# A recurrence and two dense layers: the second dense layer in three groups of 512 tokens, and a new order of the work at its start and at the kernel's front

**Profile.** One profiled execution on the slowest core, in us unless ns is written; L12 is line 12 of the kernel. 1 busy time (PEld: TensorE's weight loads), 2 busy tenths in 40 slices (PEclk: granted clock), 3 DMA queues, 4 the chain that ended last, 5 costly groups with the idle time before them and its releaser, 6 DMA issues.

```text
span 412.5 us, 10076 instructions
## 1 busy us (share of the span) xinstructions
PE 406.8 (99%) x3883; PEld 385.9 (94%) x3883; DVE 259.5 (63%) x534; ACT 278.0 (67%) x481; POOL 163.0 (40%) x130
## 2 busy tenths in 40 slices
PE   8998999999999999999999999999999999999997
PEld 5798999999999999999999999999989988998896
DVE  6687877695687759536366667866564465455460
ACT  5987557246426624622475798979779778887991
POOL 4478605223330422332078046550452254155243
PEclk9999999999999999999999999999999999999999
DMA  6994710440170049000422400000000000010001
GB/s 210 291 306 134 166 50 3 114 154 0 52 188 25 1 112 289 15 3 2 143 75 66 119 10 2 2 32 2 0 33 1 2 0 0 2 64 2 1 2 64
DMA packets 15827, 28.21 MB, mean 68 GB/s; under 512 B 2544, under 2 KB 8432, under 8 KB 15792
## 3 DMA queue, kind: packets, MB, share of 16 engines
q1 hardware_dynamic: 15404, 26.74, 21.9%
q10 hardware_dynamic: 388, 0.99, 0.7%
HBM read 25.73 MB, written 2.00 MB: 67 GB/s over the span
## 4 chain that ended last, share of the span: by engine, by line
PE 86%; ACT 6%; issue 3%; DVE 2%; POOL 1%; DMA 1%; ACTq 0%; DVEq 0%; POOLq 0%
PE bank L1240 41%; PE bank L1248 27%; PE bank L1493 10%; PE bank L1168 2%; PE bank L1183 2%; PE bank L1199 1%; ACT decay L546 1%; POOL act_lo L507 1%; PE bank L1209 1%; DMA qs<-q_t 1%; PE bank L1215 1%; PE bank L1469 1%; ACT soft L710 1%; ACT act_hi L725 0%; DVE top L807 0%
## 5 line engine op out<-in xcount | busy, mean ns | idle before, releaser
L507 POOL TENSOR_TENSOR act_lo<-hid,act_hi 128x512 fp32r<-128x512 f32 x48 | 66.0, 1407 | 96.4 <-ACT act_hi L725 96.4
L1240 PE MATMUL bank<-x_lo,wi_hi 128*128 128x256 f32 x330 | 88.6, 283 | 0.0
L1248 PE MATMUL bank<-wo_hi,act_hi 128*128 128x320 f32 x256 | 79.6, 311 | 1.0 <-DVE act_lo L231 1.0
L1248 PE MATMUL bank<-wo_hi,act_lo 128*128 128x320 f32 x256 | 79.1, 309 | 0.0
L1248 PE MATMUL bank<-wo_lo,act_hi 128*128 128x320 f32 x256 | 79.1, 309 | 0.0
L231 POOL TENSOR_TENSOR act_lo<-act,act_hi 128x512 fp32r<-128x512 f32 x28 | 36.2, 1293 | 102.7 <-ACT act_hi L573 102.7
L1240 PE MATMUL bank<-x_hi,wi_hi 128*128 128x256 f32 x220 | 64.5, 293 | 0.0
L1240 PEld LDWEIGHTS bank<-x_lo,wi_hi 128*128 128x128 f32 x330 | 63.1, 191 | 0.0
L1240 PE MATMUL bank<-x_hi,wi_lo 128*128 128x256 f32 x220 | 62.2, 283 | 0.0
L918 DVE TENSOR_TENSOR act<-bank,act 128x512 f32<-128x512 f32 x48 | 33.1, 690 | 44.0 <-ACT act L567 43.4
L567 ACT ACTIVATE act<-bank 128x512 f32<-128x512 f32 x48 | 28.7, 597 | 41.4 <-PE bank L1240 39.1
(11 more groups left out here) (154 smaller groups left out, 934.1 us busy)
## 6 DMA issues: line engine op xcount, KB each, us to landing
stage<-w_out SPq DMA_DIRECT2D x8, 640.0 KB, 4.6
decay<-neg_top_rows SPq DMA_DIRECT2D x8, 512.0 KB, 3.7
stage<-w_in SPq DMA_DIRECT2D x6, 512.0 KB, 6.9
ks<-k_t SPq DMA_DIRECT2D x12, 160.0 KB
kt<-k_tok SPq DMA_DIRECT2D x6, 320.0 KB, 6.9
out<-out_sb SPq DMA_DIRECT2D x12, 160.0 KB, 1.9
v<-v_tok SPq DMA_DIRECT2D x5, 328.0 KB, 6.3
qs<-q_t SPq DMA_DIRECT2D x10, 160.0 KB
```

Of the source, the lines that this page charges most:

```text
L507: pool.tensor_tensor(act2_lo[:, half, p, :], hid[:, p, :], act2_hi[:, half, p, :], ALU.subtract).then_inc(low2, 1)
L1240: last = pe.matmul(dst, w, x, start=(n == 0), stop=(n == len(parts) - 1))
L1248: last = pe.matmul(dst[b][:, 0:DM], a[:, t], w[:, j, :], start=(first and n == 0), stop=(last_tile and n == 2))
```

**Old kernel.**

- median of 3 runs: 414.29 us
- the profiled execution: its own time, its span: 414.31 us, 412.5 us
- TensorE matmuls busy: 406.8 us (99%)
- VectorE, ScalarE, GpSimd busy: 259.5 us (63%), 278.0 us (67%), 163.0 us (40%)
- granted TensorE clock, every slice: full
- the chain that ended last: 86% TensorE, 6% ScalarE, 3% issue, 2% VectorE
- matmuls of layers in (L1240) and out (L1248, L1493) in that chain: 41%, 27% and 10%

**Reference program.**

```python
# 2 batches x 8 heads, 768 steps, 40 features: a gated recurrence
for t in range(S):
    m_new = max(f[t] + m, i[t])
    C = exp(f[t] + m - m_new) * C + exp(i[t] - m_new) * outer(v[t], k[t])
    n = exp(f[t] + m - m_new) * n + exp(i[t] - m_new) * k[t]
    m = m_new
    y[t] = sigmoid(o[t]) * (C @ q[t]) / max(abs(n @ q[t]), 1)
x = y as (1536 tokens, 320)
# layer one, 320 -> 2048 -> 320
h = x @ w_in1;  x = (h - tanh(h)) @ w_out1
# layer two, 320 -> 2048 -> 320
h = x @ w_in2;  out = (h * tanh(log1p(exp(min(h, 20))))) @ w_out2
```

**Patch.** Layer two works on three groups of 512 tokens, so `in_wide` and `out_wide` serve all twelve units. The four blocks of the first group are turned together after step 3 of the last layer-one group (before: two blocks after step 4). Blocks 4 and 5 are turned inside the output phase of unit 0, blocks 6 to 11 one by one in the following ones. Layer one's results are kept with their last 64 features written twice, so the gathering copies on VectorE are gone and `keep` has four ScalarE copies instead of two. Unit 0's copies out of PSUM wait for all of layer one's highs instead of its last output sums. At the front, chunk 2's scans stand right behind the first state copies, and a few other operations change places.

```diff
@@ layer two's blocks @@
+    def turned_in(j):
+        if j == 1:
+            return (4, 0), (5, WB - 1)
+        return ((j + 4, 0),) if 1 < j < 8 else ()
@@ ScalarE: keep @@
             for b in range(NB):
-                last = act_.activation(x2[:, bass.ds(2 * g + b, 1), :].rearrange("p a n -> p (a n)"), acc[b][:, 0:DM],
-                                       ACT.Copy)
+                to = x2[:, bass.ds(2 * g + b, 1), :].rearrange("p a n -> p (a n)")
+                act_.activation(to[:, 0:DM], acc[b][:, 0:DM], ACT.Copy).then_inc(act_link, 1)
+                last = act_.activation(to[:, DM:3 * P], acc[b][:, 2 * P:DM], ACT.Copy)
             last.then_inc(kept, 1)
@@ ScalarE: first group of layer one @@
             tanh(0, 2)
             split_high(act_, 3)
-            split_high(act_, 4)
             high_part(0, 1)
             high_part(0, 2)
+            split_high(act_, 4)
@@ ScalarE: last group of layer one @@
-                if c is None and k == 5:
-                    for b in range(NB):
-                        x_high(y2_turned, score, b, b + 1, y2_high, early_hi)
+                if c is None and k in (4, 5):
+                    for turned in range(NB * (k - 4), NB * (k - 3)):
+                        wide_high(turned, first_turned[turned])
@@ ScalarE: front @@
         weights_from_rows(0, 1)
+        weights_from_rows(0, 2)
         weights_of(0, 0)
-        weights_from_rows(0, 2)
         weights_from_rows(0, 3)
...
         for b in range(NB):
+            x_high(y_turned, acc, b, b + 1, y_high)
             split_high(act_, 0, b)
-            x_high(y_turned, acc, b, b + 1, y_high)
@@ ScalarE: layer two @@
         exps(0, True)
         logs_and_tanhs(0, True)
         highs_of(0, 0, True)
         split_high(act_, 15)
-        x2_high(1)
-        exps(1)
-        logs_and_tanhs(1)
-        highs_of(1, 1, True)
...
+        for j in range(1, 12):
             exps(j)
-            logs_and_tanhs(j, False, WB + j if j < 8 else None)
...
+            logs_and_tanhs(j)
+            if j % PU == 0:
+                finish(j // PU - 1)
+            highs_of(j, j % 2, j == 1)
@@ VectorE: front @@
-        weigh_scores(0, 0)
-        weigh_scores(0, 1)
+        weigh_scores(0, 0, score, 3)
+        weigh_scores(0, 1, score, 3)
         dve.wait_ge(a_turned, 2)
-        split_top(1)
...
         for b in range(NB):
             mix(0, b, True)
+        split_top(1)
         for b in range(NB):
             x_low(acc, b, y_high, b + 1, x_ready)
         for b in range(NB):
             update_state(0, b, True)
+        scan_gates(2, 0)
         gate_columns(1, False, 1)
         split_low(dve, 1)
...
             residue(0, 1)
-            scan_gates(2, 0)
             residue(0, 2)
+            low_part(dve, 0, 1)
+            low_part(dve, 0, 2)
             weigh_scores(1, 2)
             weigh_scores(1, 3)
-            low_part(dve, 0, 1)
             mix(1, 0, False)
-            low_part(dve, 0, 2)
@@ VectorE: layer two @@
-        gather(1)
         clips(0, True)
-        dve.wait_ge(outs, RING + NP * G)
+        dve.wait_ge(highs, NP * G)
         for p in range(PU):
             copy_out(p)
         products(0)
...
+        for j in range(1, 12):
             clips(j)
...
+            for n, to in turned_in(j):
+                wide_low(n, hidden2[to])
             products(j)
@@ TensorE @@
+        def in_wide(j):
+            w, q = j // PU, j % PU
+            pe.wait_ge(x2_ready, (4, 4, 5, 7, 8, 9, 10, 11, 12, 12, 12, 12)[j])
             for p in range(PU):
+                if (j, p) == (2, PU - 1):
+                    pe.wait_ge(x2_ready, 6)
+                if w == 0:
+                    wait_split(pe, 8 + q, p // 2)
+                if j > 0:
+                    pe.wait_ge(copied2, PU * (j - 1) + p + 1)
+                project_in(hidden2[p][:, :], PU * q + p, wi2_hi, wi2_lo, wide_hi[w % 2],
+                           wide_lo[w % 2]).then_inc(in2_done, 1)
...
-                if c is None and k == 4:
-                    turn_first()
+                if c is None and k == 3:
+                    for turned in range(WB):
+                        turn_x2(turned, first_turned[turned])
...
+        def turn_ahead(j, n, p):
+            pe.wait_ge(copied2, PU * j + p + 1)
+            turn_x2(n, hidden2[p])
...
             for p in range(PU):
                 add_wide(j, p, range(WB)).then_inc(outs2, 1)
-                if ahead is not None and p == 0:
-                    turn_ahead(ahead)
+                if p < len(blocks):
+                    turn_ahead(j + 1, *blocks[p])
...
+        in_wide(1)
         pe.wait_ge(kept, 1 + G)
+        for j in range(1, 10):
+            out_wide(j - 1, turned_in(j))
+            in_wide(j + 1)
         in_wide(11)
```

More of the change, by code:

```diff
@@ L60, in build @@
     ident = place("ident", [P, P], F32)
+    low_half = place("low_half", [P, 1], F32)
+    x_hi = place("x_hi", [P, 3, GT], F32R)
+    x_lo = place("x_lo", [P, 3, GT], F32R)
+    front_at = at[0]
     causal = place("causal", [P, P], F32)
     ones = place("ones", [P, P], F32)
-    low_half = place("low_half", [P, 1], F32)
     ident_b = place("ident_b", [P, P], BF16)
@@ L69, in build @@
     top_parts = [place(f"top_parts{n}", [P, P], F32R) for n in range(2)]
-    x_hi = place("x_hi", [P, 3, GT], F32R)
-    x_lo = place("x_lo", [P, 3, GT], F32R)
+    cols = place("cols", [P, 96], F32)
     y = place("y", [P, NB, 3 * P], F32)
+    x_bytes = 3 * 2 * GT * 4
+    assert at[0] - front_at >= x_bytes
     stage = place("stage", [P, SLOTS, 3 * 512], F32)
-    x2 = place("x2", [P, 2 * G, DM], F32, at[0] - (SLOTS - 2) * 3 * 512 * 4)
-    assert 2 * G * DM <= (SLOTS - 2) * 3 * 512
+    x2 = place("x2", [P, 2 * G, 3 * P], F32, at[0] - (SLOTS - 2) * 3 * 512 * 4)
+    assert 2 * G * 3 * P <= (SLOTS - 2) * 3 * 512
     act_at = at[0]
@@ L134, in build @@
     assert 4 * PU * 2048 + WB * DM * 4 <= 2 * wo_size
[L135 to L140, removed]
+    tail = mix_at + 2 * wi_size
+    wide_hi = [place("wide0_hi", [P, 2, WB * L], F32R, tail),
+               place("wide1_hi", [P, 2, WB * L], F32R, act_at + RING * 2048)]
+    wide_lo = [place("wide0_lo", [P, 3, WB * L], F32R, front_at),
+               place("wide1_lo", [P, 3, WB * L], F32R, act_at + 2 * RING * 2048)]
+    masked = place("masked", [P, NB, L], F32R, tail + 2 * WB * L * 4)
+    assert tail + 2 * WB * L * 4 + NB * L * 4 <= nc.sbuf_usable_end
+    assert G == 6 and WB == PU and x_bytes == 3 * WB * L * 4 <= RING * 2048
     bank = [nc.alloc_psum_tensor(f"bank{n}", [P, 512], F32) for n in range(8)]
@@ L149, in build @@
     hidden2 = bank[4:8]
-    turn2 = bank[2:4]
+    first_turned = bank[4:8]
     wide_acc = bank[0:4]
@@ L212, in build @@
     last_sum, last_out = [s(f"last_sum{b}") for b in range(WB)], [s(f"last_out{b}") for b in range(WB)]
-    y2_ready, y2_turned, y2_high, x2_ready = s("y2_ready"), s("y2_turned"), s("y2_high"), s("x2_ready")
+    y2_turned, y2_high, x2_ready = s("y2_turned"), s("y2_high"), s("x2_ready")
+    low_begun = s("low_begun")
     dve_link = s("dve_link")
@@ L413, in _ @@
             load_weights(sp, n)
-        def store(g):
-            sp.wait_ge(final_ready, 2 * g + 2)
-            for b in range(NB):
-                sp.dma_start(out[bass.ds(g * L + b * CH * L, L), :], out_sb[:, b, :]).then_inc(stored, 16)
         def store_wide(w, i):
-            sp.dma_start(out[bass.ds((2 + 2 * w + i // NB) * L + i % NB * CH * L, L), :],
+            sp.dma_start(out[bass.ds((2 * w + i // NB) * L + i % NB * CH * L, L), :],
                          out_sb[:, i, :]).then_inc(stored, 16)
[L424 to L428, removed]
+        for w in range(2):
+            for i in range(WB):
+                sp.wait_ge(final_ready, WB * w + i + 1)
+                store_wide(w, i)
         for i in range(WB):
             sp.wait_ge(last_out[i], 1)
-            store_wide(1, i)
+            store_wide(2, i)
         sp.wait_ge(stored, 16 * NB * G)
@@ L553, in weights_of, with x_high, wide_high @@
             act_.activation(d, d, ACT.Exp).then_inc(weights, 1)
-        def x_high(turned, src, b, n, sem_out, to=x_hi):
+        def x_high(turned, src, b, n, sem_out):
             act_.wait_ge(turned, n)
-            act_.activation(to[:, 0:2, b * L:(b + 1) * L], src[b][:, 0:2 * P].rearrange("p (t n) -> p t n", t=2),
+            act_.activation(x_hi[:, 0:2, b * L:(b + 1) * L], src[b][:, 0:2 * P].rearrange("p (t n) -> p t n", t=2),
                             ACT.Copy).then_inc(act_link, 1)
-            act_.activation(to[:, 2, b * L:(b + 1) * L], src[b][:, 2 * P:3 * P], ACT.Copy,
+            act_.activation(x_hi[:, 2, b * L:(b + 1) * L], src[b][:, 2 * P:3 * P], ACT.Copy,
                             scale=low_half[:, 0:1]).then_inc(sem_out, 1)
+        def wide_high(n, src):
+            w, i = n // WB % 2, n % WB
+            cols_ = slice(i * L, (i + 1) * L)
+            act_.wait_ge(y2_turned, n + 1)
+            if n >= NB:
```

(161 more changed lines are left out.)

57 lines of the change are left out of this document (5 added, 52 removed).

**Predicted.** The prediction took TensorE, busy 99% of the span at full clock, to bound the kernel. It summed 414.3 + 1.5 (layer two) - 0.7 (front) to about 415.1 us, range 411.5 to 418.

**After the run.** The kernel now needs 0.64% more time.

The changed kernel took 416.82 us (median of 4 runs, 416.35 to 417.44); against the kernel before the ratio is 1.0064, 95% interval 1.0039 to 1.009, so it is slower by 0.4 to 0.9%. The forecast was 415.1 us. The profiled execution took 417.44 us, with a span of 415.6 us (before: 414.31 and 412.5).

What follows compares the result with a forecast made beforehand.

Steps and rivals of the forecast that it cites:

- 1.5 us for layer two: Layer two: 4.5 us of added waits, less 1.8 us saved and some 0.6 us, taken as about 1.5 us net loss.
- 0.7 us for the front: Front: chunk-2 scans leave the stretch with a 1.05 us TensorE wait but stand ahead of the first residue; 0.7 us gain.
- The gain that was named: Front: chunk-2 scans leave the stretch that made TensorE wait 1.05 us.
- 4.5 us of waits: Unit 0's output phase: about 1 us for the first lows, about 3.5 us for blocks 4 and 5 awaiting copies.
- 1.8 and 0.6 us saved: Layer two: 1.8 us from wide matmuls and returned idle; some 0.6 us from idle and transposes no longer in the way.
- The saving of the wide matmuls: Layer two's input phases: four blocks of 256-column matmuls become 512-column ones, 0.39 us saved each, 1.6 us in all.
- The 0.2 us of idle that was to come back: Layer two: copies no longer waiting for the last sums give back 0.2 us of TensorE idle.
- The other side: Second unit's copies come early, both waits vanish, front gains its full 1 us and more: 411 us; no separate chance given.

**Why the direction was right and the size was wrong.**

**What was forecast.** 414.3 us, plus 1.5 us for layer two, less 0.7 us for the front: 415.1 us, 0.8 us slower. Measured: 416.82 us, some 2.6 us slower (ratio 1.0064, 1.0039 to 1.009).

**The main cause: the front lost time where a gain was forecast.** The step that failed is "I take 0.7 us of gain" for the front, a sum with no term for the load of chunk 1's q and k and none for the clock. In the changed kernel TensorE stands idle for 2.47 us near 21 us, until q and k of chunk 1 have landed, and about 2 us later the granted clock is at half (1.2 instead of 2.4 GHz) for about 3.4 us; 32 input matmuls that took 3.97 us before took 5.39 us. The gain that was named did come: the 1.05 us wait near 33 us is gone, and layer one begins 0.46 us earlier. Even so the kernel was 1.85 us behind by the first turned block of chunk 1, near 50 us. In the profiled execution the miss is 2.3 us (the span grew by 3.1 us, not by 0.8): 1.85 us lost at the front in place of 0.7 gained, less 0.34 us that the middle gave back, plus 0.1 us of layer two. Of 15 runs of the changed kernel 13 show a fallen clock. The other two took 414.91 and 415.09 us, near the forecast, while the nine with a fall on the same chip have a median of 417.06 us, 2 us more; whether those two also waited for q and k is not known.

**What brings the wait.** The kernel before with the new order of the front alone waits 2.40 us at the same place (its time alone would not show it: ratio 1.0027, 0.9994 to 1.006). With the new places in memory alone it doesn't wait there at all. Counted from the issue of q's load to its use, the two traces with the old order have 10.0 and 9.9 us, and those with the new order 12.1 us alone and 11.3 and 11.6 us in the changed kernel. So in these traces the order brings the wait, not the places. In the changed kernel the load was also issued 0.6 us later (11.82 against 11.23 us), but with the new places alone it was issued later still, at 12.34 us, and was in time. Issuing q and k ahead of a weight unit moved the wait to the weights (2.62 us) and cost more, 420.26 us. The forecast looked at engines only. In the kernel before q and k had no margin: the weight load of the matmuls that use them waited 0.20 us for them, and the DMA engines were full from 8 us on. Both stand in the first trace. In the changed kernel TensorE was there about half a microsecond sooner. How the order of compute instructions makes a load land 1.3 us or more later is not shown. The changed kernel moved 230 GB/s from 20 to 22 us where the one before moved 348, and its loads of the next values were issued earlier (14.88 instead of 15.33 us), but neither was isolated.

**What brings the fall stays open in part.** In the traces it follows idle stretches of TensorE, of 1.75 to 2.68 us, but not each of them: with the order alone a wait of 2.40 us passed at full clock in the profiled run, and so did the wait of 1.81 us in layer two of the changed kernel. The page TensorE: Matmul & The Clock Gate of the Trainium skill, in its section What's actually happening, says that the activity is watched by a window that runs freely and isn't reset by the kernel's start. By that rule equal waits can end differently from run to run, and these traces agree: 2.47 us with a fall, 2.40 us without. But the wait for q and k is not all of it. Runs without the full clock were 9 of 11 with the whole change (4 of 26 of the kernel before beside it), 6 of 12 with the new order alone (3 of 15), 3 of 11 with the new places alone (4 of 26), 4 of 6 with the old order in the changed kernel (4 of 20), and 6 of 9 in the changed kernel without the q and k loads. Why the last two fell so often is not shown.

**Layer two came out right in its net, and in part by luck.** Forecast: a net loss of 1.5 us. It went from 184.15 to 185.74 us, 1.6 us more, and 185.80 in a second trace. The forecast's own terms, 4.5 us of waits less 1.8 and 0.6 us saved, add up to 2.1 us and not to 1.5, so the close agreement owes something to a slip in the sum. The mechanism is the one named: layer two works in twelve units, and blocks 4 and 5 of 128 tokens are now turned (transposed) inside the output phase of unit 0. TensorE waits 0.30 us for the first low part, 0.30 us for block 4's bank and 1.81 us for block 5's bank, which is free only when all four copies of the next unit are done. Unit 0's output phase took 10.32 us instead of 7.04. Three terms differ. The waits came to 2.4 us and the refilling of the matmul pipeline behind them to some more, not 4.5 us; the last of the four copies began 24.9 us after layer two's start, where the forecast took over the 26.1 us of the kernel before. The saving of the wide matmuls was 0.28 us a unit and not 0.39, since a unit of 32 took 7.39 us and not the 7.28 us that the rows gave; the last four units also rose by 0.11 us each. The 0.2 us of idle that was to come back stayed, a wait of 0.20 us ahead of unit 1. By phases: 3.28 us more for unit 0's output, 0.65 us less for the input phases of units 0 to 3, 0.45 us more for those of units 8 to 11, and 1.5 us less for all the rest, where fewer transposes stand. With block 5 turned two tiles later, layer two took 184.91 us.

**A gain that was not forecast.** Layer one's input matmuls became cheaper by the new places in memory: 16 of them went from 1.91 to 1.86 us in the kernel before with only the places changed, and the stretch from its first turned block of chunk 1 to layer two was 1.4 us shorter. In the changed kernel the same stretch is 0.34 us shorter, with six more transposes and a wait of 0.4 us in it, so the gain hid part of the loss.

**The other side.** 411 us was given for waits that vanish and a front that gains its full 1 us. No wait in layer two vanished, and the front lost.

**What to carry to other kernels.**

Where the DMA engines are full, each load that TensorE uses without a wait is a possible wait: look up when it landed, not only who waited before, above all when the change brings TensorE there sooner. Where a turned block borrows a bank, its wait is for the last copy of that bank, so put it behind as much TensorE work as the next phase's need allows, and price the place that it moves the wait to. Read the clock column and the count of matmuls of a window and not only busy time, as a fall to half speed looks like a busy engine.

**What the runs showed of the hardware that was not expected.**

- The distance from one fp32r matmul to the next depends on where the operands lie: 120 ns for 256 columns with x_hi and x_lo in the old places, 117 ns in the new ones (the weights moved too); for 512 columns 227 ns (7.28 us for 32) in one group of the changed kernel and 231 ns (7.39 us) in the two that use the other buffers, with the weights in the same place. What property of the place does it wasn't tried.
- An idle stretch of 2.5 us was followed, 2 us after its end, by about 3.4 us at half clock, while TensorE was already busy again. With q and k issued ahead of a weight unit the fall began some 0.3 us after the end of the wait of 2.62 us. Nearly the same wait, 2.40 us, with the order alone left the clock full.
- A load's time from issue to use went from 10.0 to 12.1 us when only compute instructions changed places; all DMA engines were full.
